# A fused attention, experts and feed-forward kernel: the block's exit without the drain of GpSimd's software DMA queue

### Which function is being tuned?

```python
state = zeros(B, H, D, D)                      # B 4, H 8, S 768, D 48
for t in range(S):
    state = alpha[:, :, t, :, None] * state + einsum('bhd,bhe->bhde', k[:, :, t], v[:, :, t])
    y[:, :, t] = einsum('bhd,bhde->bhe', q[:, :, t], state)
x = y.transpose(0, 2, 1, 3).reshape(B * S, H * D)          # 3072 x 384
expert_idx = argmax(normalized(x) @ normalized(expert_emb).T / tau, axis=1)
for e in range(8):
    mask = expert_idx == e
    out[mask] = gate_w[mask, None] * (maximum(x[mask] @ w1[e], 0) @ w2[e])
h = maximum(maximum(out @ m1, out @ m2), out @ m3)         # 3072 x 768
result = h @ m_out                                         # 3072 x 384
```

### What was edited?

The block is opened with a flag. Without it, the block ends with GpSimd draining its software DMA queue, and then the engines meet. With it, this drain is left out, and the block ends with a meeting by semaphores alone. No data, no DMA and no wait of the engines' own programs is changed.

```diff
-    block = nc.Block()
+    block = nc.Block(no_gpsimd_drain=True)
     blk = block.__enter__()
```

### Where does the old version spend its time?

One profiled execution on the slowest core, in us unless ns is written; L12 is line 12 of the kernel. 1 busy time (PEld: TensorE's weight loads), 2 busy tenths in 40 slices (PEclk: granted clock), 3 DMA queues, 4 the chain that ended last, 5 costly groups with the idle time before them and its releaser, 6 DMA issues.

```text
span 714.3 us, 13437 instructions
## 1 busy us (share of the span) xinstructions
PE 681.6 (95%) x5277; PEld 611.0 (86%) x5278; DVE 306.1 (43%) x666; ACT 270.3 (38%) x586; POOL 337.6 (47%) x272
## 2 busy tenths in 40 slices
PE   5899999967989999999999999999999999999995
PEld 5788888855979999999999988888888888888885
DVE  7889998986611221212221344223223223233221
ACT  5788999872425344334342122111111111112110
POOL 5234444553656688687689356340530432410112
PEclk9999999987999999999999999999999999999998
DMA  9999896113462983452633042020020000000001
GB/s 193 206 194 201 213 206 171 69 71 117 174 213 79 260 320 116 158 201 72 226 76 102 37 151 73 12 96 12 24 96 0 22 22 11 22 11 1 22 23 44
DMA packets 130868, 77.08 MB, mean 108 GB/s; under 512 B 106000, under 2 KB 121128, under 8 KB 130800
## 3 DMA queue, kind: packets, MB, share of 16 engines
q1 hardware_dynamic: 121840, 61.08, 31.3%
q0 software_dynamic: 4032, 9.80, 3.7%
q10 hardware_dynamic: 4928, 5.29, 2.4%
HBM read 61.72 MB, written 14.44 MB: 107 GB/s over the span
## 4 chain that ended last, share of the span: by engine, by line
PE 78%; issue 12%; DVE 3%; POOL 2%; ACT 0%; POOLq 0%; DVEq 0%
PE bank L1662 46%; PE bank L1689 5%; PE bank L1690 5%; PE bank L1691 5%; PE bank L1429 4%; PE bank L1526 3%; PE bank L1467 3%; PE bank L1535 2%; PE bank L1477 2%; PE bank L1637 2%; PE bank L1514 1%; POOL out L661 1%; PE bank L1456 1%; PE bank L1420 1%; DVE hTl L1338 0%
## 5 line engine op out<-in xcount | busy, mean ns | idle before, releaser
L1662 PE MATMUL bank<-yh,ml 128*128 128x512 f32 x324 | 127.6, 394 | 0.0
L1662 PE MATMUL bank<-yh,mh 128*128 128x512 f32 x324 | 126.9, 392 | 0.0
L661 POOL DMA_INDIRECT out<-oo,ids x24 | 23.6, 985 | 197.3 <-DVE oo L1369 197.3
L602 POOL TENSOR_TENSOR wsp<-raw,wsp 128x1536 fp32r<-128x1536 f32 x28 | 97.6, 3510 | 27.1 <-ACT wsp L899 27.0
L1338 DVE SCALAR_TENSOR_TENSOR hTl<-bank,hTh 128x384 fp32r<-128x384 f32 (+4 forms) x64 | 37.1, 579 | 163.7 <-ACT hTh L881 163.4
L1662 PE MATMUL bank<-yl,mh 128*128 128x512 f32 x324 | 91.8, 392 | 0.0
L1662 PE MATMUL bank<-xh,wsp 128*128 128x384 f32 (+6 forms) x402 | 84.8, 347 | 3.7 <-issue 2.7
L951 ACT CAST gh<-t 128x512 fp32r<-128x512 f32 x36 | 22.3, 620 | 154.0 <-DVE t L1380 154.0
L1662 PEld LDWEIGHTS bank<-xh,wsp 128*128 128x128 f32 x402 | 71.3, 191 | 5.5 <-issue 4.3
L881 ACT ACTIVATE hTh<-bank 128x384 fp32r<-128x384 f32 (+4 forms) x64 | 32.6, 510 | 106.2 <-PE bank L1662 106.2
L1662 PEld LDWEIGHTS bank<-yl,mh 128*128 128x128 f32 x324 | 60.9, 188 | 13.6
(11 more groups left out here) (258 smaller groups left out, 1232.0 us busy)
## 6 DMA issues: line engine op xcount, KB each, us to landing
raw<-in_moe_w SPq DMA_DIRECT2D x14, 1536.0 KB, 6.7
nat<-in_k SPq DMA_DIRECT2D x32, 144.0 KB, 3.1
nat<-in_q SPq DMA_DIRECT2D x32, 144.0 KB, 4.1
vt<-in_v SPq DMA_DIRECT2D x32, 144.0 KB, 3.1
attention_rows<-xc SPq DMA_DIRECT2D x4, 1152.0 KB, 6.6
yT_ff<-expert_columns SPq DMA_DIRECT2D x6, 768.0 KB, 4.9
nat<-in_alpha SPq DMA_DIRECT2D x30, 144.0 KB, 3.8
stg<-in_moe_w SPq DMA_DIRECT2D x3, 1152.0 KB, 17.6
```

The lines of the kernel that those rows point to most:

```text
L602: g.tensor_tensor(wsp[:, to, 1, n, part], raw[:, n, part], wsp[:, to, 0, n, part].bitcast(f32), ALU.subtract).then_inc(w_lo[n], 1)
L661: g.indirect_dma_start(out=out, out_offset=bass.IndirectOffsetOnAxis(ap=ids[:, i, 0:1], axis=0), in_=oo[i % 2][:], in_offset=None).then_in ...
L1662: last = mm(o, x, y, start=(n == 0), stop=(n == len(todo) - 1))
```

### How fast was the old version?

| what | value |
|---|---|
| time, median of 3 runs | 718.96 us (716.21 to 719.14) |
| span of the profiled execution | 714.3 us |
| TensorE busy with matmuls | 681.6 us, 95% |
| GpSimd busy | 337.6 us, 47% |
| VectorE busy | 306.1 us, 43% |
| ScalarE busy | 270.3 us, 38% |
| software DMA queue (q0) | 4032 packets, 9.80 MB, 3.7% of 16 engines |

### What was expected?

The prediction took TensorE to set the pace up to the last tile, with only the exit tail at stake. From 718.96 us it subtracted 3.0 us for the drain, giving 716.0 us, 0.4% less; range 713.0 to 719.3 us.

### What happened to the run time?

Run time stayed within half a per cent, down by 0.49%.

With the flag the kernel took 714.06 us in the median of 6 runs (711.84 to 716.43); the kernel before took 718.11 us in the median of its 6 runs (716.21 to 719.14). The ratio is 0.9951, with a 95% interval of 0.9928 to 0.9973, so about 3.5 us are gone. The ratio is estimated from the runs of both kernels; the medians alone differ by 4.05 us, and the interval, 1.9 to 5.2 us, holds both.

The account below looks back on a forecast made before the run.

Parts of the forecast that it names:

- The place: Tail behind GpSimd's last scatter: nothing changes before it; 6.7 us from 707.58 to 714.3 us without a busy instruction at stake.
- What stays: At the exit: the last scatter's landing (708.0 to 708.8 us) and SyncE's wait remain, leaving 5.5 us for three things.
- The share of the drain: At the exit: GpSimd's drain estimated at a little over half of 5.5 us, about 3 us saved; bounds 0 and 5.5.
- its base: Whole kernel before the change: 718.96 us, from which the forecast subtracted 3.0 us.
- the three (drain, meeting, close): At the exit, behind the landing: drain, engines' meeting and program close share 5.5 us; no row parts them, only the drain goes.
- The other side: At the exit: drain hidden behind the landing, semaphore meeting about 1 us longer, giving 720 us; slower by over 0.5% had 0.05.
- The chances: Whole kernel: 0.38 faster by over 0.5% (under 715.4 us), 0.57 within 0.5%, 0.05 slower by over 0.5%.
- The range: Whole kernel: 713.0 to 719.3 us, widened on both sides because runs of before spread over 2.9 us.

### Why was the prediction right in direction and range, and where it was too small?

**The main cause.** At the exit GpSimd's drain ended at 714.04, 6.46 us after the last scatter's instruction (707.58), because 78 software DMAs had been issued since the start and no drain stood between; it takes about 0.082 us for each. Drains that began with all transfers landed took 6.45 us with 78 such DMAs since the last drain, 5.47 with 66, 4.81 with 58, 0.37 with 4 and 0.05 with none. All other engines were at the meeting by 709.43. The flag takes the drain away and with it 4.6 us from the end of the kernel. With that one drain put back by hand into the changed kernel, the tail from the last scatter's instruction to the end was 6.7 us again, against 2.1 us, and the time was 0.9981 of before (0.9957 to 1.0005). With the exit as before and three more drains in stretches where GpSimd had slack, so that only 8 DMAs lay behind the last one, the tail was 2.2 us and the time 0.9936 of before (0.9914 to 0.9958).

**The place: right.** The prediction said that nothing changes until GpSimd's last scatter is issued, and that the stake is the 6.7 us behind it. The tail shrank by 4.6 us there, and the measured ratios (0.9951 and 0.9938) leave no need for another part.

**What stays: right.** It kept the landing of the last scatter and SyncE's wait for it, and left 5.5 us for the drain, the meeting and the close. SyncE stood ready at 709.43, 0.6 us later than the last bytes at 708.8 that the prediction counted from.

**The share of the drain: the step that missed its size.** It took "a little over half of the 5.5 us", about 3 us. The drain held 4.6 of the 5.5 us; 0.6 us of the rest is SyncE on its way to the meeting, and the meeting and the close together take 0.2 us behind the drain. The first comparison of the changed kernel with the one before gave 0.9951 (about 3.5 us), the second 0.9938 (about 4.4 us); both intervals hold the 4.6 us (0.9936). The forecast time, 716.0 us, lay 1.9 us above the 714.06 us measured; 0.85 us of this is its base, a median of 718.96 us in 3 runs that became 718.11 in 6. The prediction also said that no row parts the three (drain, meeting, close). The chain of waits does not, as its last piece of 1.19 us is only the drain up to the end of the scatter's instruction. The view of the exit line does: it shows GpSimd's drain with 7648 ns and SyncE's with its start at 709.4. With these two rows the sum would have been 718.96 - 4.6 = 714.4 us.

**The other side: not there.** As the way to a slower kernel it named a drain hidden behind the landing and a meeting that takes 1 us longer, a price that no row gave. The landing was hidden behind the drain, and the meeting by semaphores, with one more instruction of each of the other engines, takes 0.05 us more.

**The chances.** A little more than a third (0.38) went to faster by over 0.5%, and 0.57 to within 0.5%. The first comparison (0.9951) lies at that line and the second (0.9938) past it, so it is partly luck that the first fell on the likelier side. With the drain read at its length, a change of 0.64%, faster by over 0.5% would have had more than half.

**Spread.** The range, 713.0 to 719.3 us, was widened for the scatter of the runs, rightly: single executions of the kernel before ran from 714.72 to 722.30 us on one chip, and two profiled executions of the changed kernel ended the last scatter's instruction 3.3 us apart. In the first, TensorE stood 3.7 us on one line of the attention with no dependency to wait for, and the granted clock was 0.83 from 80 to 90 us, right behind the longer stop, against 1.00 before. A kernel without the flag stood 3.9 us on the same matmuls, so the flag is not the cause. Why it does so in some executions and not in others stays open.

**What stays open.** The runs show that a drain's length goes with the number of software DMAs since the last drain, and not what GpSimd does with each of them. Gathers, stores of records and scatters were not told apart, beyond that 54 of the first two kinds and 4 scatters together take 4.81 us, as the same 0.082 us each would have it; by rows moved, of which six of the gathers have only 16 to 48 and not 128, it would be 4.4 us.

The Trainium skill, in "PSUM — Partial Sum Buffer", section "Engine vs sequencer instructions", says that a drain waits for the engine to go fully idle. The trace agrees for VectorE, whose drain starts with the last copy (705.8 us) and ends 0.6 us later, at 706.4, right behind the copy's end at 706.35. For GpSimd idleness is not enough: with GpSimd idle and all transfers landed, the drain took 6.45 us, and there the measurement decides.

### What carries over to other kernels?

Where GpSimd issues many indirect DMAs, look at its drain on the exit line and at when the last of the other engines comes: the difference is what the drain costs. In this kernel SyncE already waits for the semaphores of all scatters, so the landing stayed covered when the drain was left out; a kernel in which no engine waits for them would lose that, which no run here tried. Where the drain is to stay, drains in stretches where GpSimd has slack pay the backlog early: three of them in the slack, with the exit unchanged, gave 0.9936 of the time before, about the same as the flag (0.9938). The Trainium skill, in "DMA: Bandwidth & Descriptors", section "Two DMAs through the same engine are not ordered", says that once the full increment of the completion semaphore has arrived, the data has landed; the trace agrees: SyncE sees the last scatter's semaphore at 709.2 us, 0.4 us after its last bytes at 708.8.

### What did the runs show of the hardware that was not expected?

- A drain of GpSimd with nothing behind it takes 0.05 us, with 78 landed software DMAs behind it 6.45 us; five lengths lie on 0.04 us + 0.082 us for each DMA within 0.02 us, although six of the gathers move only 16 to 48 rows and not 128.
- With a short backlog (8 scatters, the last still under way) the drain ends about 0.35 us after SyncE has seen the last landing (710.75 against 710.4 us), so it waits for both.
- Waiting for the landing before the drain made the tail longer, 8.5 us against 6.7 us, because the drain otherwise works on its backlog while the last scatter is under way: it began 1.85 us after that scatter's instruction ended and still took 6.45 us.
